# ScalarE's order in the value steps: exponential ahead of the copy of transposed probabilities

### Which function is being tuned?

```python
mask = q_bucket[:, :, :, None] == k_bucket[:, :, None, :]
scores = scale * np.matmul(q, k.transpose(0, 1, 3, 2))
scores = np.where(mask, scores, -1000000000.0)
scores = scores - np.max(scores, axis=-1, keepdims=True)
attn = np.exp(scores)
attn = attn / (np.sum(attn, axis=-1, keepdims=True) + 1e-09)
attn_out = np.matmul(attn, v)          # 2 batches, 8 heads, 768 x 64
...
# each of the 1536 tokens goes to its top expert of 8 (capacity 384):
h = np.maximum(np.einsum('ecd,edf->ecf', disp, w1), 0.0)
y = np.einsum('ecf,efd->ecd', h, w2)
```

### What does the change do?

In the odd steps of every pair that has one before it, and in steps 9 and 11 of the first pair, ScalarE's program has the exponential of tile t first and then the copy of pT1 of tile t-2 (and the split of step 1). Even steps stay as they are. These odd steps are those in which TensorE has a value run.

```diff
@@ -584,13 +584,18 @@
                 for t in range(TILES):
                     if prev and t in (2, 8):
                         xT_copy(i - 1, t // 8, prev_warm)
+
+                    first = t % 2 == 1 and (prev or t > UNITS * 2)
+                    if first:
+                        exp(i, t, par, warm)
                     if t >= 2:
                         pT1_copy(i, t - 2, warm)
                     elif prev:
                         pT1_copy(i - 1, TILES - 2 + t, prev_warm)
                     if nxt and t in PREP_STEPS:
                         prep_high(i + 1, PREP_STEPS.index(t), prep_ps)
-                    exp(i, t, par, warm)
+                    if not first:
+                        exp(i, t, par, warm)
                     if weights and t < FT:
                         first_w1_high(t)
                     elif weights:
```

### Where does the old version spend its time?

One profiled execution on the slowest core, in us unless ns is written; L12 is line 12 of the kernel. 1 busy time (PEld: TensorE's weight loads), 2 busy tenths in 40 slices (PEclk: granted clock), 3 DMA queues, 4 the chain that ended last, 5 costly groups with the idle time before them and its releaser, 6 DMA issues.

```text
span 462.8 us, 8580 instructions
## 1 busy us (share of the span) xinstructions
PE 444.4 (96%) x2876; PEld 346.2 (75%) x2877; DVE 331.2 (72%) x691; ACT 267.3 (58%) x556; POOL 78.9 (17%) x93
## 2 busy tenths in 40 slices
PE   5898999999999999999999998999999999999995
PEld 2566676776776777777766576999999999989894
DVE  4986878788778777788786762985858585858551
ACT  4875766667567566666687423773737373737340
POOL 8400202003002020030046251001010101010101
PEclk9999999999999999999999999999999999999999
DMA  7676487666956799729761438467574758484300
GB/s 137 139 147 153 97 176 230 134 153 192 200 158 169 158 249 296 201 79 203 232 240 54 182 140 264 158 216 272 170 275 165 275 153 294 142 299 136 126 1 32
DMA packets 58548, 82.10 MB, mean 177 GB/s; under 512 B 29350, under 2 KB 32406, under 8 KB 58520
## 3 DMA queue, kind: packets, MB, share of 16 engines
q1 hardware_dynamic: 54424, 75.03, 57.0%
q0 software_dynamic: 2240, 6.31, 3.5%
q10 hardware_dynamic: 1856, 0.40, 0.4%
HBM read 47.24 MB, written 17.08 MB: 139 GB/s over the span
## 4 chain that ended last, share of the span: by engine, by line
PE 85%; DVE 4%; DMA 3%; SPq 3%; ACT 1%; issue 1%; POOL 1%; POOLq 0%; ACTq 0%
PE score_ps L1382 17%; PE score_ps L1396 17%; PE score_ps L1155 14%; PE pv_ps L1183 14%; PE pT_ps L1168 13%; SPq L279 2%; PE prep_ps L1097 2%; PE score_ps L1312 1%; PE prep_ps L1200 1%; PE pT_ps L1368 1%; PE score_ps L1334 1%; PE prep_ps L1201 1%; PE prep_ps L1118 1%; SPq L283 1%; DVE split L747 1%
## 5 line engine op out<-in xcount | busy, mean ns | idle before, releaser
L780 DVE TENSOR_REDUCE one_negmax<-score_ps 128x1 f32<-128x768 f32 x96 | 91.1, 948 | 18.8 <-PE score_ps L1155 18.7
L550 ACT ACTIVATE probs<-score_ps,exp_coef 128x768 f32<-128x768 f32 x96 | 95.4, 993 | 3.9 <-DVE exp_coef L783 2.7
L562 ACT ACTIVATE probsT<-pT_ps 128x384 f32<-128x384 f32 x96 | 47.3, 492 | 76.6 <-PE pT_ps L1168 76.5
L1168 PEld LDWEIGHTS pT_ps<-ident,probs 128*128 128x128 f32 x576 | 64.8, 140 | 30.5 <-issue 19.1
L1168 PE MATMUL pT_ps<-ident,probs 128*128 128x128 f32 x576 | 81.2, 277 | 1.2 <-DVE probsT L793 1.1
L1183 PE MATMUL pv_ps<-probsT,v_in 128*64 128x384 f32 x384 | 72.6, 499 | 0.4 <-ACT xT_half L570 0.4
L793 DVE COPY probsT<-pT_ps 128x384 f32<-128x384 f32 x96 | 53.2, 554 | 23.4 <-PE pT_ps L1168 22.7
L1155 PE MATMUL score_ps<-hi_mask 128*128 128x384 f32 x192 | 57.6, 381 | 3.0 <-DMA hi_mask<-mask_rows 1.1
L439 POOL TENSOR_TENSOR whole<-split 128x384 f32<-128x384 f32 x28 | 28.0, 999 | 166.2 <-DVE split L747 166.2
L686 ACT ACTIVATE w_hi<-w_raw 128x512 fp32r<-128x512 f32 x56 | 35.1, 627 | 30.9 <-PE score_ps L1396 30.1
L1155 PE MATMUL score_ps<-lo_hi 128*128 128x384 f32 x192 | 49.4, 338 | 0.0
(11 more groups left out here) (175 smaller groups left out, 691.1 us busy)
## 6 DMA issues: line engine op xcount, KB each, us to landing
w_raw<-in_moe_w SPq DMA_DIRECT2D x16, 2048.0 KB, 8.6
lo_hi<-split SPq DMA_DIRECT2D x29, 384.0 KB, 6.8
dispatch<-zero_row SPq DMA_DIRECT2D x6, 1028.0 KB, 6.2
hi_mask<-split SPq DMA_DIRECT2D x14, 384.0 KB, 6.8
slots<-dispatch SPq DMA_DIRECT2D x7, 514.0 KB, 3.8
q_in<-in_q SPq DMA_DIRECT2D x32, 96.0 KB, 3.2
v_in<-in_v SPq DMA_DIRECT2D x8, 384.0 KB, 3.5
out_moe<-zero_row SPq DMA_DIRECT2D x6, 512.0 KB, 6.7
```

What stands on the lines that cost most here:

```text
L550: act.activation(probs[:, t % NP, :].rearrange("p (a c) -> p a c", a=2), score_ps[t % 2][:, :, 0:HALF], ACT.Exp, bias=exp_coef[:, t, 1:2], ...
L562: act.activation(probsT[:, j // JH, h, JH:J, (j % JH) * P:(j % JH + 1) * P], pT_ps[1][:, 0:HALF].rearrange("p (a c) -> p a c", a=JH), ACT. ...
L780: ve.tensor_reduce(one_negmax[:, t, 1:2], score_ps[t % 2][:, :, 0:HALF], AX.XY, ALU.max, negate=True).then_inc(s.max_done, 1)
L1168: last = pe.transpose(pT_ps[bank_n][:, a * P:(a + 1) * P], probs[:, t % NP, kt * P:(kt + 1) * P], ident[:])
```

### How fast was the old version?

| | |
|---|---|
| time, median of 3 | 464.5 us (464.36 to 464.72) |
| profiled execution | 464.66 us, span 462.8 us |
| PE busy | 444.4 us (96%) |
| PEld busy (weight loads) | 346.2 us (75%) |
| DVE busy | 331.2 us (72%) |
| ACT busy | 267.3 us (58%) |
| chain that ended last | PE 85%, DVE 4%, ACT 1% |
| exponential, L550 | x96, mean 993 ns |
| copy of pT1, L562 | x96, mean 492 ns, 76.6 us idle before, 76.5 of them for PE pT_ps L1168 |

### What was expected?

TensorE was taken to bound the attention pairs; 0.3 + 0.35 + 0.1 lost and 0.3 gained made 0.4 to 0.5 us a pair, +2.7 us over six, about 0.4 back in the last: 466.8 us, 8 in 10 between 463.9 and 469.0.

### What happened to the run time?

Run time went up by 0.85%.

| | before | after |
|---|---|---|
| time, median | 464.61 us (464.36 to 465.83, 4 runs) | 468.67 us (468.53 to 469.98, 4 runs) |
| ratio to before | | 1.0085, 95% interval 1.0066 to 1.0104 |
| profiled execution, its span | 464.66, 462.8 us | 469.98, 468.1 us |
| first to last score loads (attention) | 235.5 us | 239.6 us |

The kernel is slower by 4.1 us. The profiled execution of the changed kernel is 1.3 us above its median: its first score loads come at 16.09 us against 14.68, before the change acts.

A forecast was written before the change was run, and what follows sets the result against it.

The forecast's parts named there:

- The gain in step 0: Start of step 1's scores: they no longer wait for the preceding odd step's exponential, gaining the 0.17 us TensorE stood idle.
- The waits in steps 4 and 6: TensorE's second bank of transposes waits for the later pT1 copy of steps 3 and 5: 0.3 and 0.35 us lost.
- a small gain: Score loads after the exponentials of steps 3 and 5 come earlier: about 0.05 to 0.1 us gained each.
- The delay of the split in step 1: Copy and split in step 1 slip by 0.12 us, delaying low half and preparation transposes: 0.1 us a pair lost.
- The last pair: Final attention pair, where TensorE has 2.35 us idle in 34: may give back about 0.4 us.
- The way to the other side: VectorE's lateness in steps 3 and 5 shrinks, copies are never waited for, only gains remain: 462.5 us; faster given 0.20.

### Why was the prediction right in direction and too small in size?

The forecast was a loss of about 2.3 us, 464.5 to 466.8 us, with a range up to 469.0. Measured were 464.6 and 468.7 us: a loss of 4.1 us (ratio 1.0085, 1.0066 to 1.0104), inside the range. The direction and the main mechanism were right; one term of the sum was much too small: at most 0.05 us a pair for step 2, where 0.35 us were measured.

**The main cause.** ScalarE's program runs in order, and the exponential of an odd step waits for coefficients from VectorE. With the exponential in front, the copy of pT1 (the second PSUM bank of transposed probabilities, which TensorE's next transposes need empty) and, in step 1, the split that prepares the next pair wait for those coefficients and then for the exponential's 0.99 us. In steps 1, 3 and 5 VectorE has other work ahead of the maximum, and the coefficients are done only 0.26, 0.44 and 0.58 us behind the start of the step's transposes (pair from 167.11 us). So the copy starts 1.36, 1.46 and 1.60 us behind that start, where it was 0.92, 0.92 and 0.91 us before the change. TensorE, which was busy for 34.00 of 34 us, stands still in the step that follows: steps 2, 4 and 6 grew by 0.35, 0.16 and 0.41 us. With the swap in steps 3 and 5 alone, steps 4 and 6 grew by 0.17 and 0.41; with it in step 1 alone, step 2 grew by 0.16; with it in steps 7, 9 and 11 alone no step grew by more than 0.03 us in the mean and the kernel took 463.37 us, less than the 464.75 us that the kernel before took beside it. In these late steps the coefficients are done before the transposes start (0.18 us before, in step 11), and the copy keeps its 0.91 us. It is not the step that decides: in step 1, with VectorE's other work put behind the maximum, the whole change cost nothing in step 2 (1.79 us, and 1.87 before the change). So the same swap gains or loses by whether the coefficients are there. For step 3 alone, no run took VectorE's lateness away; there its part is read from the timeline.

Lines of steps 3 and 5 before the change, transposes of step 3 and then the copies of both:

```profile
171.90 0.64 PEld L1168 LDWEIGHTS pT_ps<-ident,probs 128*128 128x128 f32 x6 [0.60 <-ACT probs L550]
...
172.82 0.49 ACT L562 ACTIVATE probsT<-pT_ps 128x384 f32<-128x384 f32 x1 [1.19 <-PE pT_ps L1168]
...
177.58 0.49 ACT L562 ACTIVATE probsT<-pT_ps 128x384 f32<-128x384 f32 x1 [1.57 <-PE pT_ps L1168]
```

The Trainium skill says in "TensorE: Matmul & The Clock Gate", section "Architectural detail: the array is 16× 32×32, not 1× 128×128", that the queues of ScalarE and VectorE are strictly first in, first out. The trace agrees: before the change ScalarE was idle for 1.19 us ahead of the copy of step 3, which started at 172.82 us, though the exponential behind it had had its coefficients since 172.33 us; with the exponential in front, it started 0.04 us after its coefficients (177.06 and 177.10 us).

**The gain in step 0: right.** The prediction read that the scores of step 1 wait for the exponential of the last odd step and would come 0.17 us earlier. Step 0 fell from 1.89 to 1.68 us, and did so too with the swap in steps 7, 9 and 11 alone.

**The waits in steps 4 and 6: right.** The prediction put the copy behind an exponential that starts at its late coefficients, and found that the second bank's transposes would wait 0.3 and 0.35 us, less a small gain. In the trace they wait 0.32 and 0.46 us, and the steps grew by 0.16 and 0.41 us, 0.57 us together where the sum had 0.55 to 0.6. When VectorE's row sums were moved from step 4 to step 6, out of the way of the maximum of step 5, its coefficients came 0.4 us earlier against TensorE, step 6 fell from 2.75 to 2.40 us, and the kernel from 468.67 to 467.01 us. That shows that VectorE's lateness makes this wait.

**The delay of the split in step 1: the step that failed.** The prediction priced it at 0.1 us lost, and set 0.05 to 0.1 us gained in the same step against it, as the scores of step 3 come earlier: at most 0.05 us in all. Measured: +0.35 us in step 2, six times a run. The 0.3 us between the two, six times, are the whole difference between the 2.3 us forecast and the 4.1 measured. The gain was right: when the split came as early as before the change, step 2 took 1.79 us instead of 1.87. The slip of the split was wrong. It was taken as 0.12 us; measured as the mean of pairs 2 to 6 (of 0 to 7), the split starts 1.30 us behind the transposes of its step before the change, 1.54 with the swap in step 1 alone and 1.73 with the whole change. These slips of 0.24 and 0.43 us go into step 2 in full: 1.79 and 0.24 make the 2.03 us measured, 1.79 and 0.43 the 2.22. Step 1 of the pair from 162.53 us before the change:

```profile
164.88 0.51 PE L1155 MATMUL score_ps<-lo_hi 128*128 128x384 f32 x2
...
165.58 0.94 DVE L780 TENSOR_REDUCE one_negmax<-score_ps 128x1 f32<-128x768 f32 x1
...
166.56 0.26 DVE L783 SCALAR_TENSOR_TENSOR exp_coef<-one_negmax 128x2 f32<-128x2 f32 x1
166.75 0.64 PEld L1168 LDWEIGHTS pT_ps<-ident,probs 128*128 128x128 f32 x6 [0.60 <-issue]
...
167.67 0.49 ACT L562 ACTIVATE probsT<-pT_ps 128x384 f32<-128x384 f32 x1 [1.63 <-PE pT_ps L1168]
...
168.06 0.48 ACT L542 ACTIVATE split<-prep_ps 128x384 fp32r<-128x384 f32 x1
```

Two things were missing in the 0.12 us. First, these lines already give more: coefficients done at 166.82 us, the exponential 0.04 us later and the copy 0.98 us behind its start put the copy at 167.84 us, 0.17 us late. With the swap in step 1 alone, pair 6 has just that (0.18 us), and in pairs 2 to 5 the exponential starts 0.11 to 0.12 us after its coefficients end and not 0.04, which makes 0.23 to 0.27. Second, the terms were added as if they were independent. The 0.2 us that step 0 gains moves the scores and transposes of step 1 forward, and VectorE's maximum does not follow: VectorE works without idle time from the start of step 0 to this maximum, 3.05 us before (162.53 to 165.58) and 3.04 after (167.11 to 170.15). So the maximum started 0.19 us after the scores' end before (165.58 against 165.39 us), and 0.39 us after (170.15 against 169.76). The coefficients are then late by 0.2 us more against TensorE, which is the rest of the 0.43. When VectorE's work ahead of that maximum, the low half of a split, was put behind it, in the whole change, step 0 kept its 1.68 us and step 2 fell from 2.22 to 1.79. So in the middle pairs the gain was handed back one step later.

**The last pair: right in its sum, in part by luck.** 0.4 us back were forecast from its idle time; it is 0.43 us shorter. The forecast named no steps, and the 0.43 us are what is left of larger parts: steps 0, 2, 3 and 6 are shorter by 0.20, 0.46, 0.10 and 0.46 us, steps 4 and 8 longer by 0.36 and 0.46. In step 2 it is the predicted gain: the scores of step 3 used to wait 0.44 us for the exponential of step 1.

```profile
230.13 0.30 PEld L1155 LDWEIGHTS score_ps<-hi_mask 128*128 128x128 f32 x2 [0.44 <-ACT probs L550]
```

**The way to the other side didn't come.** The prediction's strongest way to a faster kernel, 462.5 us, had VectorE's lateness in steps 3 and 5 shrink, as the earlier exponentials let ScalarE deliver its splits sooner. In step 1 the split came later (1.73 us behind the transposes instead of 1.30). In step 3 the coefficients were done 0.44 us behind the start of the transposes, 0.43 before the change, and in step 5 the coefficients started 0.42 us behind the transposes against 0.28 before.

### What carries over to other kernels?

In an engine that works in order, moving one instruction ahead of another also puts the other behind the first one's waits: before such a swap, compare when the inputs of both come, step by step, since the same swap gained in steps 7 to 11 and lost in 1 to 5. Apply it only in the steps where the instruction that goes first has its input in time; here that alone made a slower kernel (+0.85%) one that is faster by 0.17% (0.02 to 0.32%). And when a step gets shorter, ask which of the engines that feed the next one will follow: a gain of 0.2 us came back as 0.2 us more waiting one step later.

### What was not expected of the hardware?

The small operation on VectorE that makes the coefficients does not always take the same time. In every kernel here it took 0.16 us each time that GpSimd had no tensor operation under way (73 of 96 in the changed kernel), and 0.19 to 0.29 us in all but one of those times that it had. In step 1 of the changed kernel:

```profile
170.38 1.00 POOL L439 TENSOR_TENSOR whole<-split 128x384 f32<-128x384 f32 x1 [19.86 <-DVE split L752]
...
171.13 0.26 DVE L788 SCALAR_TENSOR_TENSOR exp_coef<-one_negmax 128x2 f32<-128x2 f32 x1
```

GpSimd's operation ends at 171.38 us and VectorE's at 171.39, and the other long ones in the middle pairs too end within 0.03 us of GpSimd's. The same 0.25 to 0.27 us stood in step 1 before the change and with the swap in step 1 alone. When VectorE's low half, which GpSimd's operation waits for, was put behind the maximum, GpSimd started after the coefficients, and in step 1 they took 0.16 us in every pair. No run changed GpSimd's operation alone.

The exponential starts 0.04 us after the coefficients' end in most of the odd steps (182.13 and 182.17 us), but 0.11 to 0.12 us after it in step 1 of pairs 2 to 5. It does so too where the coefficients took 0.16 us, so the longer operation does not explain it, and the cause stays open.
